# A slot table built from bfloat16 one-hots, and one weight piece ahead of the plan of the second pass

**Profiler page.** How to read it: one execution, slowest core, us unless ns; L and a number is a source line. 1 busy time by engine, 2 the same in 40 slices (tenths; PEclk the granted TensorE clock), 3 DMA queues, 4 the chain that set the end, 5 groups by cost and what they waited for, 6 DMA issues and landing times. The chain is left out here.

```text
span 1884.9 us, 35766 instructions
## 1 busy us (share of the span) xinstructions
PE 1422.4 (75%) x11222; PEld 1157.0 (61%) x11223; DVE 1086.9 (58%) x2864; ACT 645.6 (34%) x961; POOL 328.9 (17%) x404
## 2 busy tenths in 40 slices
PE   1659969633244433487999999999299999999997
PEld 0213337432133322386888888888189999999996
DVE  0124413266577777784666777777556656656653
ACT  0101112154411111003555555555244444444442
POOL 1000000000000000002444444442212222222222
PEclk8779989655555555558999999999699999999999
DMA  9755557488622222001111222223411111111110
GB/s 188 221 208 184 194 163 254 147 281 286 221 90 90 67 70 87 3 31 53 38 50 48 74 86 85 88 87 98 131 44 47 52 44 51 45 45 49 47 41 4
DMA packets 91727, 192.97 MB, mean 102 GB/s; under 512 B 10469, under 2 KB 59642, under 8 KB 89844
## 3 DMA queue, kind: packets, MB, share of 16 engines
q1 hardware_dynamic: 76356, 146.98, 24.4%
q0 software_dynamic: 15296, 45.00, 7.7%
HBM read 138.02 MB, written 56.28 MB: 103 GB/s over the span
## 5 line engine op out<-in xcount | busy, mean ns | idle before, releaser
L1350 PE MATMUL two_psh<-two_xT,up_high 128*128 128x256 f16 x1472 | 360.7, 275 | 0.9 <-DVE two_xT L1519 0.9
L1367 PE MATMUL two_psy<-down_high,two_hT 128*128 x1472 | 360.0, 273 | 0.8 <-DVE two_hT L1510 0.8
L1367 PE MATMUL one_psy<-down_high,one_hT 128*128 (+1 forms) x1280 | 317.0, 276 | 0.6 <-DVE one_hT L1510 0.6
L1350 PE MATMUL one_psh<-one_xT,up_high 128*128 128x256 f16 x1280 | 315.5, 275 | 0.8 <-DVE one_xT L1519 0.8
L1350 PE MATMUL two_psh<-two_xT,up_low 128*128 128x256 f16 x736 | 202.1, 275 | 0.0
L1367 PE MATMUL two_psy<-down_low,two_hT 128*128 x736 | 200.6, 273 | 0.0
L1367 PE MATMUL one_psy<-down_low,one_hT 128*128 (+1 forms) x640 | 176.6, 276 | 0.0
L625 PE MATMUL greedy_psx<-greedy_reached,greedy_best_open 128*88 128x77 bf16 (+1 forms) x672 | 67.6, 272 | 143.7 <-DVE greedy_reached L704 143.7
L1350 PE MATMUL one_psh<-one_xT,up_low 128*128 128x256 f16 x640 | 175.9, 275 | 0.0
L1510 DVE TENSOR_TENSOR two_hT<-two_hid,two_hT 128x1024 f16<-128x1024 f32 x92 | 112.4, 1222 | 84.7 <-ACT two_hT L1414 84.7
L1350 PEld LDWEIGHTS two_psh<-two_xT,up_high 128*128 x1472 | 145.0, 99 | 18.2 <-issue 1.1
(11 more groups left out here) (276 smaller groups left out, 2609.8 us busy)
## 6 DMA issues: line engine op xcount, KB each, us to landing
stage<-in_moe_w SPq DMA_DIRECT2D x64, 1024.0 KB, 5.3
two_xg<-x_scratch SPq DMA_DIRECT2D x46, 265.0 KB, 2.7
zr<-z_scratch SPq DMA_DIRECT2D x20, 512.0 KB, 3.7
u_scratch<-ut SPq DMA_DIRECT2D x20, 512.0 KB, 2.8
z_scratch<-zt SPq DMA_DIRECT2D x21, 480.0 KB
uc<-u_scratch SPq DMA_DIRECT2D x21, 480.0 KB
xt<-in_x SPq DMA_DIRECT2D x21, 468.0 KB
y_scratch<-yt SPq DMA_DIRECT2D x21, 468.0 KB
```

The lines of the kernel that those rows point to most:

```text
L1350: last = nc.tensor.matmul(psh[:, j, :], weights.up[a][:, bass.ds(e, 1), k * F + j * P:k * F + (j + 1) * P].rearrange("p o f -> p (o f)"), ...
L1367: last = nc.tensor.matmul(psy[:, q, 0:W], hT[s][:, a, j, q * P:(q + 1) * P], weights.down[b][:, bass.ds(e, 1), j, 0:W], start=(j == 0 and ...
```

**Timings so far.**

| what | value |
|---|---|
| median of 3 runs | 1894.72 us (1889.57 to 1898.25) |
| the profiled execution's own time | 1886.75 us |
| its span | 1884.9 us |
| TensorE busy | 1422.4 us (75%) |
| VectorE busy | 1086.9 us (58%) |
| first to last column of the slot table (first one-hot to the last TensorE product) | 802.23 to 840.74 us |
| VectorE's wait for the counts in `slot_table` | 1.45 us |
| TensorE's idle time ahead of the second pass's first tile | 31.5 us |
| granted TensorE clock, 786 to 860 us | 0.50 |

**Computes.**

```python
def reference(x, filt_r, filt_i, moe_*, moe2_*):            # x: 4 x 2496 x 256
    y = irfft(rfft(x, axis=1) * (filt_r + 1j * filt_i))      # 9984 tokens of 256
    # experts, first pass: greedy by score, at most 9984 // 8 = 1248 tokens for each of 8 experts
    for idx in argsort(-(y @ w_gate).flatten()):
        tok, e = idx // 8, idx % 8
        if assigned[tok] < 0 and counts[e] < 1248:
            assigned[tok] = e; counts[e] += 1
    x1[assigned == e] = relu(y[assigned == e] @ w1[e]) @ w2[e]
    # experts, second pass: the expert with the largest cosine, no limit
    logits = norm(x1) @ norm(expert_emb).T / tau
    out[m] = softmax_weight[m] * (relu(x1[m] @ w1[e]) @ w2[e])   # m = tokens whose argmax is e
```

**Change tried.** The one-hots, rows and the iota that they compare with become bfloat16. A token number is split into its upper part and its lower seven bits, each with a row of its own, and one matmul adds both; the table is then put together as 128 times the upper part plus the lower. The check whether a token has an owner at all is dropped (its row number is then 0 and the token number plus one of such a place is 0 as well), and the sum over experts is done with three additions. In the last block of the first pass the copy of the row counts and one of the remaining weight pieces are moved ahead of the plan.

```diff
+        iot, iob = sb("iota", [P, P]), sb("iota16", [P, P], BF16)
-        hot = [sb(f"hot{s}", [P, P]) for s in range(RING)]
-        row = [sb(f"row{s}", [P, T]) for s in range(RING)]
+        hot = [sb(f"hot{s}", [P, P], BF16) for s in range(RING)]
+        row = [sb(f"row{s}", [P, 2, T], BF16) for s in range(RING)]
...
-                nc.tensor.matmul(psb[:, :], hot[s][:, :], row[s][:, :], start=first, stop=final).then_inc(placed, 1)
+                nc.tensor.matmul(psb[:, :, :], hot[s][:, :], row[s][:, :, :], start=first, stop=final).then_inc(placed, 1)
...
             V.tensor_copy(ownb[:, :, :], owner[:, :, :]).then_inc(owned, 1)
+            step(V.tensor_copy(iob[:, :], iot[:, :]))
+            step(V.tensor_copy(ident_i[:, :], ident_plus[:, :]))
+            step(V.tensor_scalar(si[:, :], ident_i[:, :], 7, None, ALU.arith_shift_right))
+            step(V.tensor_scalar(part[:, :], ident_i[:, :], P - 1, None, ALU.bitwise_and))
+            step(V.tensor_copy(digit[0][:, :], si[:, :]))
+            step(V.tensor_copy(digit[1][:, :], part[:, :]))
             dve.wait_ge(ranked, 1)
...
-            step(V.tensor_reduce(slot[:, :], slot_e[:, :, :].rearrange("p e c -> p c e"), AX.X, ALU.add))
-            step(V.tensor_reduce(has[:, :], owner[:, :, :].rearrange("p e c -> p c e"), AX.X, ALU.add))
-            step(V.tensor_scalar(has[:, :], has[:, :], -NOWHERE, NOWHERE, ALU.mult, ALU.add))
-            step(V.tensor_tensor(si[:, :], slot[:, :], has[:, :], ALU.add))
+            step(V.tensor_tensor(four[:, :, :], slot_e[:, 0:H, :], slot_e[:, H:E, :], ALU.add))
+            step(V.tensor_tensor(two[:, :, :], four[:, 0:H // 2, :], four[:, H // 2:H, :], ALU.add))
+            step(V.tensor_tensor(si[:, :], two[:, 0, :], two[:, 1, :], ALU.add))
...
-                V.tensor_scalar(hot[s][:, :], iot[:, :], low[:, bass.ds(c, 1)], None, ALU.is_equal)
-                V.tensor_scalar(row[s][:, :], iot[:, 0:T], tile[:, bass.ds(c, 1)], ident_plus[:, bass.ds(c, 1)],
-                                ALU.is_equal, ALU.mult).then_inc(hot_ok, 1)
+                V.tensor_scalar(hot[s][:, :], iob[:, :], low[:, bass.ds(c, 1)], None, ALU.is_equal)
+                for k in range(2):
+                    last = V.tensor_scalar(row[s][:, k, :], iob[:, 0:T], tile[:, bass.ds(c, 1)], digit[k][:, bass.ds(c, 1)],
+                                           ALU.is_equal, ALU.mult)
+                last.then_inc(hot_ok, 1)
...
-            step(V.tensor_copy(table[:, :], psb[:, :]))
+            step(V.tensor_copy(table[:, :], psb[:, 1, :]))
+            step(V.scalar_tensor_tensor(table[:, :], psb[:, 0, :], float(P), table[:, :], ALU.mult, ALU.add))
...
             if sort:
+                plan.count(dve)
+                weights.low(dve, 1, REFILLED // 4, REFILLED % 4)
                 plan.pairs(dve)
-                weights.split_low(dve, 1, REFILLED)
+                weights.split_low(dve, 1, REFILLED + 1)
...
+    def count(self, dve):
+        V, run = self.nc.vector, self.route.run[0:1, :]
+        V.tensor_copy(self.last[:, :], run).then_inc(self.counted, 1)
+        V.memset(self.nothing[:, 0:ROW], 0.0).then_inc(self.blank, 1)
...
     def pairs(self, dve):
-        V.tensor_copy(self.last[:, :], run).then_inc(self.counted, 1)
-        V.memset(self.nothing[:, 0:ROW], 0.0).then_inc(self.blank, 1)
```

More of the change, by code:

```diff
@@ L504 @@
 BIG = 1.0e9
-NOWHERE = 1.0e6
 FAR = 2.0 ** 17
@@ L827, in slot_table @@
         ones, trib, trif = sb("ones", [P, P], BF16), sb("trib", [P, P], BF16), sb("trif", [P, P])
-        iot = sb("iota", [P, P])
+        iot, iob = sb("iota", [P, P]), sb("iota16", [P, P], BF16)
         adj = sb("adj", [P, E])
-        slot, has, low, tile = (sb(n, [P, C]) for n in ("slot", "has", "low", "tile"))
+        low, tile = (sb(n, [P, C]) for n in ("low", "tile"))
+        four, two = sb("four", [P, H, C]), sb("two", [P, H // 2, C])
+        ident_i, digit = sb("ident", [P, C], I32), [sb(f"digit{k}", [P, C]) for k in range(2)]
         si, part = sb("si", [P, C], I32), sb("part", [P, C], I32)
-        hot = [sb(f"hot{s}", [P, P]) for s in range(RING)]
-        row = [sb(f"row{s}", [P, T]) for s in range(RING)]
+        hot = [sb(f"hot{s}", [P, P], BF16) for s in range(RING)]
+        row = [sb(f"row{s}", [P, 2, T], BF16) for s in range(RING)]
         psw = ctx.enter_context(nc.psum_tensor(f"{name}_psw", [P, 2, 512], F32))
         pso = ctx.enter_context(nc.psum_tensor(f"{name}_pso", [P, 2, 512], F32))
-        psb = ctx.enter_context(nc.psum_tensor(f"{name}_psb", [P, T], F32))
+        psb = ctx.enter_context(nc.psum_tensor(f"{name}_psb", [P, 2, T], F32))
         chain_sem = ctx.enter_context(nc.semaphore(f"{name}_chain"))
```

**Forecast.** The prediction took VectorE to set the pace in the slot table and the page blanking to hold up the seam. Its terms, 14 - 3 - 6 = 5 us slower, gave 1899.5 us, with a range of 1891 to 1908.

**After the run.** Run time stayed within half a per cent, up by 0.29%.

The changed kernel takes 1898.61 us (median of 22 runs, 1893.03 to 1904.87), the one before 1893.19 us in the same session (22 runs, 1887.74 to 1899.43). The ratio is 1.0029, with a 95% interval of 1.0019 to 1.0040: 5.4 us slower. The profiled execution took 1897.45 us, its span is 1895.6 us.

The account below looks back on a forecast made before the run.

Parts of the forecast that it names:

- The large term: Slot table: three VectorE instructions a column for two, 0.59 us for 0.43, times 88 columns, 14 us more.
- The gain between the passes: Seam between the passes: one weight piece, the last weight load and the page blanking end 6 us earlier, all counting.
- the part that grows with elements: Slot table's VectorE instructions: about 0.5 ns an element, halved by bfloat16, leaving 0.17 us a one-hot, 0.21 a row.
- 3 us for the sum over experts: Before the columns: two reductions of 1.85 us and two small instructions become three additions, 3 us less.
- The six preparations: Slot table: six new preparations, some 1.4 us, fit into VectorE's wait of 1.45 us for the counts.
- The extra step behind the last column: End of the slot table: costs 0.3 us, which the shorter TensorE tail gives back.

**Why the prediction was right, and where a term was off.**

The forecast was 5 us slower, 1899.5 us, inside half a per cent; measured were 5.4 us (interval 3.6 to 7.6) and 1898.61. The large term was right, with its mechanism. The gain between the passes was about half of its forecast, and the sum came out this near partly by luck.

**The main cause: three VectorE instructions a column of the slot table instead of two.** The forecast read from the starts of the instructions that VectorE, not TensorE, paced the old table, since the pitch of 0.43 us was there in the first columns, before anything could wait. It then put 0.17 us on a bfloat16 one-hot and 0.21 on each row, 0.59 a column, 14 us for 88. The trace after has 0.17 and twice 0.21, 0.583 a column where it was 0.427: 88 times 0.157 is 13.8 us. With the table alone changed the kernel was 13 us slower (8 to 18), its table 10.6 us longer. With the two rows written by one instruction and everything else of the change kept, the reordering of the weight piece too, a column took 0.458 us and the table was 10.9 us shorter than in the changed kernel. The kernel was then 5.9 us faster than the one before, where the changed one was 5.4 us slower. So the extra instruction, operands included, is shown to be the cause; the elements and TensorE's answers stayed as they were and are not.

**What bfloat16 gave.** The forecast took half of the part that grows with elements, as an estimate. The one-hot went from 0.20 to 0.17 us for 128 elements, which is that half at about 0.5 ns an element. The Trainium skill, "VectorE: DVE Perf Modes", section "The perf-mode tier table", has `tensor_scalar` on bfloat16 in SBUF at twice the rate of float32; this trace agrees. The rest of an instruction, by this estimate 0.13 us for the one-hot and 0.19 for a row, did not shrink, and there were more of them. How much of that rest is the instruction and how much its operands was not tested. A one-hot reads one per-partition operand and a row two. VectorE instructions on two elements with constants alone, which wait for nothing between them, start only 0.07 us apart in the kernel before:

```profile
1357.65 0.17 DVE L1477 TENSOR_SCALAR two_factor<-two_most 128x2 int32<-128x2 int32 x1
1357.72 0.16 DVE L1478 TENSOR_SCALAR two_inverse<-two_most 128x2 int32<-128x2 int32 x1
1357.79 0.16 DVE L1480 TENSOR_SCALAR two_missing<-two_xg 128x2 f32<-128x2 f32 x1
```

So it may be the per-partition operands that make up most of the price.

**What the table gave back.** Forecast were 3 us for the sum over experts. Before, 4.29 us lay between the start of the first reduction and the next step that both kernels have; after, 1.22 from the first addition: 3.1 us. The six preparations were forecast to fit into VectorE's wait of 1.45 us for TensorE's counts in the table: the wait that is left is 0.18 us, and the path up to the sum over experts became 0.1 us longer (11.94 to 12.06). The extra step behind the last column was to be paid for by the shorter tail of TensorE: from the last one-hot to the next block it was 2.95 us, now 2.88.

**The term that was off: 6 us in the seam between the two passes.** The forecast had one weight piece end 6 us earlier ahead of the plan, and with it the last weight load and the blanking of the pages behind that load; "the whole 6 us counts". That step took the start of the blanking for its end, and the blanking for the last thing that the block waits for. The start did come 6.27 us earlier, but the landing only 4.2, and the second pass's first load only 2.9. With the reordering alone the kernel was 4.2 us faster (1.5 to 6.8).

What fits the 2.1 us that the landing lost is that there was more to move. In the kernel before, the last four scatters of the first pass were done before the weight load began; now they go out beside the load and the blanking, 3.7 MB instead of 3.2 at about the same 220 GB/s, which is 2.3 us by estimate. When the blanking was held back by 5.9 us, with the weight piece kept ahead, it landed only 0.9 us later and the kernel took 1.0030 of the time before, the same as the changed kernel: its start alone does not set its end.

The other 1.4 us are GpSimd's. It leaves the block when its scatters have landed and a DRAIN of 4.30 us behind them is over. Counted from the last step of the row counts, that was at 12.8 us in the kernel before, far ahead of the blanking's 22.5. In the changed kernel the scatters landed 7 us later, beside the blanking, and the DRAIN was over at 19.8, 1.5 us after the blanking had landed at 18.3. With the blanking held back, GpSimd was done at 13.8, and the first load came 0.4 us earlier than in the changed kernel. In all six kernels of this study the block is left within 0.2 us of the later of the two ends, SyncE's and GpSimd's: GpSimd's in the three with the early blanking, SyncE's in the other three.

**Where luck comes in.** By the stages of the two traces the change costs 10.6 less 2.9, 7.7 us, just beyond the upper edge of the measured interval (7.6). The forecast's 14 less 3 for the table, 11 us, is close to those 10.6; its 6 for the seam is twice the 2.9, and this error brings the sum down to 5, nearer to the 5.4. One profiled execution of each kernel, with stage lengths that vary by some tenths (the unchanged seam took 23.35 and 24.04 us in two kernels), doesn't settle what became of the rest.

**What to carry to other kernels.**

Where an engine works through many short instructions, look at the distance between their starts in the first rounds, before a ring can fill: it tells who sets the pace even when both engines look full. On such an engine a narrower type that needs one instruction more can be a loss: here the same bfloat16 table cost 10.6 us with three instructions a column and came out even (54.1 us for 54.3) with two, though the sum over experts had become 3.1 us shorter. Whether the number of instructions sets the price or that of their per-partition operands was not separated here, so look at both.

A transfer that is started earlier need not end earlier by as much: here 6.3 us at the start were 4.2 at the landing, as other transfers were still to go out. Count the bytes that are still to be moved when it starts, and ask whose transfers it delays: here they were GpSimd's, and GpSimd became the last to leave the block. Where a view of waits names an engine that has long been idle, look at all engines' last instructions in the block.

**What the runs showed of the hardware that was not expected.**

A `scalar_tensor_tensor` that wrote 160 bfloat16 elements, with the iota and the float32 digits broadcast, occupied VectorE for 0.30 us; two `tensor_scalar` of 80 took 0.42. If its part without elements is the 0.13 us estimated for a one-hot, it takes about 1 ns an element, four times the quarter of a nanosecond of the bfloat16 `tensor_scalar`. Only one size was run, so this split is an estimate.

At the end of the first pass's last block GpSimd's DRAIN took 4.30 us in all six kernels, whether the blanking was already going out or not. Where the scatters ahead of it landed late, that was time on the path: the SyncE queue then waited 1.6, 1.0 and 1.6 us more at the block's end in the three kernels with the early blanking, and 0.2 in the three others. The view of waits puts this down to TensorE's queue, which had been idle for over 20 us. What GpSimd does in these 4.30 us, no run shows.
